# Linear attention and two MLPs on one core: the hidden tile g in two banks of PSUM, its rests on VectorE, three banks for the up-projections

**Profile.** One profiled execution on the slowest core, in us unless ns is written; L12 is line 12 of the kernel. 1 busy time (PEld: TensorE's weight loads), 2 busy tenths in 40 slices (PEclk: granted clock), 3 DMA queues, 4 the chain that ended last, 5 costly groups with the idle time before them and its releaser, 6 DMA issues.

```text
span 999.0 us, 15621 instructions
## 1 busy us (share of the span) xinstructions
PE 984.9 (99%) x5728; PEld 940.3 (94%) x5728; DVE 584.6 (59%) x937; ACT 415.7 (42%) x674; POOL 545.0 (55%) x557
## 2 busy tenths in 40 slices
PE   7999999999999999999999999999999999999998
PEld 6899999989999999999999999999899999999997
DVE  5688777965454454544545456555655555555555
ACT  4877777876455333253333633333321113021110
POOL 4833333599998831645317998999921342531111
PEclk9999999999999999999999999999999999999999
DMA  7222223316779754554542735875985565665531
GB/s 205 75 76 74 81 79 118 118 57 237 257 253 357 293 191 171 204 192 171 190 171 104 271 132 232 302 280 233 357 302 208 200 223 218 222 238 216 190 117 63
DMA packets 45216, 191.77 MB, mean 192 GB/s; under 512 B 22240, under 2 KB 24288, under 8 KB 32096
## 3 DMA queue, kind: packets, MB, share of 16 engines
q1 hardware_dynamic: 45008, 190.72, 53.6%
q10 hardware_dynamic: 144, 0.20, 0.1%
HBM read 134.81 MB, written 56.10 MB: 191 GB/s over the span
## 4 chain that ended last, share of the span: by engine, by line
PE 93%; DVE 2%; POOL 1%; ACT 1%; issue 1%; SPq 1%; DMA 0%; DVEq 0%
PE y_ps L727 20%; PE ab_ps L704 16%; PE y_ps L731 15%; PE d_ps L704 12%; PE b_ps L704 9%; PE a_ps L704 6%; PE num_ps L627 5%; PE proj_ps L578 4%; PE kv_ps L597 4%; PE q_tr_ps L609 1%; POOL x_ops L368 1%; DVE den L1016 1%; PE kv_ps L591 1%; DMA a_raw<-w_in 0%; SPq L451 0%
## 5 line engine op out<-in xcount | busy, mean ns | idle before, releaser
L345 POOL TENSOR_TENSOR g_split<-hid,g_split 128x384 fp32r<-128x384 f32 x168 | 166.4, 1019 | 315.4 <-ACT g_split L945 315.4
L1116 DVE TENSOR_TENSOR x<-y_ps,x 128x384 f32<-128x384 f32 (+1 forms) x258 | 155.4, 604 | 127.1 <-PE y_ps L727 81.0
L727 PE MATMUL y_ps<-g_split,dn_w 128*128 128x384 f32 x1152 | 203.3, 334 | 0.4 <-DVE x L1113 0.4
L727 PEld LDWEIGHTS y_ps<-g_split,dn_w 128*128 128x128 f32 x1152 | 200.0, 188 | 0.7 <-DVE x L1113 0.7
L704 PE MATMUL ab_ps<-x_ops,up_w 128*128 128x384 f32 x900 | 171.2, 335 | 0.0
L704 PEld LDWEIGHTS ab_ps<-x_ops,up_w 128*128 128x128 f32 x900 | 157.9, 188 | 1.3
L731 PE MATMUL y_ps<-dn_w,g_split 128*128 128x512 f32 x648 | 150.0, 390 | 0.0
L731 PEld LDWEIGHTS y_ps<-dn_w,g_split 128*128 128x128 f32 x648 | 121.3, 188 | 24.9 <-issue 0.2
L704 PE MATMUL d_ps<-x_ops,up_w 128*128 128x384 f32 x720 | 144.1, 334 | 0.0
L704 PEld LDWEIGHTS d_ps<-x_ops,up_w 128*128 128x128 f32 x720 | 126.5, 188 | 0.0
L704 PE MATMUL b_ps<-x_ops,up_w 128*128 128x384 f32 x540 | 108.0, 334 | 0.0
(11 more groups left out here) (68 smaller groups left out, 1213.4 us busy)
## 6 DMA issues: line engine op xcount, KB each, us to landing
up_w<-up_kept SPq DMA_DIRECT2D x40, 1792.0 KB, 7.4
up_kept<-up_w SPq DMA_DIRECT2D x20, 1792.0 KB, 9.2
dn_w<-dn_kept SPq DMA_DIRECT2D x28, 1024.0 KB, 4.8
dn_kept<-dn_w SPq DMA_DIRECT2D x14, 1024.0 KB, 6.7
d_raw<-w_out SPq DMA_DIRECT2D x14, 512.0 KB, 4.7
q_in<-q_t SPq DMA_DIRECT2D x8, 576.0 KB, 3.9
out<-x SPq DMA_DIRECT2D x18, 256.0 KB, 6.2
v_one<-v_n SPq DMA_DIRECT2D x32, 128.0 KB, 3.5
```

The costliest lines, as they stand in the source:

```text
L345: nc.gpsimd.tensor_tensor(g_split[:, q % 2, 1, at, :], hid[:, u % 3, at, :], g_split[:, q % 2, 0, at, :].bitcast(F32), ALU.subtract).then_ ...
L727: mm = nc.tensor.matmul(y_ps[:, o % 3, 0:HALF], dn_w[:, q % 2, wp, c, r % KC * P:(r % KC + 1) * P], g, start=c == 0 and m == 0, stop=c == ...
L1116: nc.vector.tensor_tensor(to, of, to, ALU.add).then_inc(y_summed, 1)
```

**Timings so far.**

| | before |
|---|---|
| median of 3 runs | 1000.4 us (1000.21 to 1001.41) |
| the profiled execution, its own time | 1000.82 us |
| its span in the profile | 999.0 us |
| TensorE busy, matmuls (PE) | 984.9 us, 99% |
| VectorE (DVE) busy | 584.6 us, 59% |
| GpSimd (POOL) busy | 545.0 us, 55% |
| ScalarE (ACT) busy | 415.7 us, 42% |

**Task.**

```python
def phi(x):
    proj = np.einsum('bhsd,df->bhsf', x, w_phi)            # 4 x 8 heads, 576 rows, 64 -> 128
    proj = proj - np.max(np.abs(proj), axis=-1, keepdims=True)
    return np.concatenate([np.exp(proj), np.exp(-proj)], axis=-1)
x = (num / den)                                            # attention, reshaped to 2304 tokens x 512
r = np.maximum(x @ w_in, 0.0)                              # 512 -> 2048
x = (r * r) @ w_out                                        # 2048 -> 512
gate = 1.0 / (1.0 + np.exp(-(x @ w_gate)))                 # 512 -> 1536
out = (gate * (x @ w_val)) @ w_out2                        # 1536 -> 512
```

**Patch.**

`g` no longer lies in `hid`: the squares and the gated products are written to `g_ps`, two banks of PSUM, one half of a slice (two tiles of 384 columns) at a time. ScalarE reads the top from there, and VectorE makes the rest from there, one 128x768 instruction for each half in place of GpSimd's two of 128x384. The second half of a slice is written once the rest of the first is made. In the second MLP the first tile is copied from `hid` to `g_ps` by ScalarE (`move_first`). VectorE does the work in `finish`: after results 1 and 3 of the down-projection that runs beside it, or, for the first slice of a block, after the first two additions of the second slice's first unit. The up-projections have three banks: one each for `bank_a`, `bank_b` and `bank_d`, and wait for the unit before in place of the one before that.

```diff
--- before.py
+++ after.py
@@ -54,6 +54,7 @@
     YN = 2 * KC
     ON = TB // P
     OPS = 7
+    YB = 3
     assert 2 * D == P and DF == P and TILES == 9 and KC == 4 and DM == 512 and NB * TB == TOKENS
 
     up_kept = nc.dram_tensor("up_kept", [PREP_UP, P, 2 * OPS * 256], F32, kind="Internal").ap()
@@ -114,14 +115,12 @@
         hid = ctx.enter_context(nc.sbuf_tensor("hid", [P, 3, 4, HALF], F32))
         up_w = (up_w0, up_w1, up_w2)
 
-        ab0_ps = ctx.enter_context(nc.psum_tensor("ab0_ps", [P, 2, 512], F32))
-        b1_ps = ctx.enter_context(nc.psum_tensor("b1_ps", [P, 512], F32))
-        y_ps = ctx.enter_context(nc.psum_tensor("y_ps", [P, 3, 512], F32))
         d_ps = ctx.enter_context(nc.psum_tensor("d_ps", [P, 512], F32))
-        a1_ps = ctx.enter_context(nc.psum_tensor("a1_ps", [P, 512], F32))
-        bank_a = (ab0_ps[:, 0, 0:HALF], a1_ps[:, 0:HALF])
-        bank_b = (ab0_ps[:, 1, 0:HALF], b1_ps[:, 0:HALF])
-        bank_d = (d_ps[:, 0:HALF], d_ps[:, 0:HALF])
+        g_ps = ctx.enter_context(nc.psum_tensor("g_ps", [P, 2, 512], F32))
+        y_ps = ctx.enter_context(nc.psum_tensor("y_ps", [P, YB, 512], F32))
+        b_ps = ctx.enter_context(nc.psum_tensor("b_ps", [P, 512], F32))
+        a_ps = ctx.enter_context(nc.psum_tensor("a_ps", [P, 512], F32))
+        bank_a, bank_b, bank_d = a_ps[:, 0:HALF], b_ps[:, 0:HALF], d_ps[:, 0:HALF]
 
         HALVES = (slice(1, 3), slice(0, 4, 3))
 
@@ -159,7 +158,7 @@
         dn_landed = [sem(f"dn_landed{i}") for i in range(2)]
         diff_set, diff0_set, x_hi, x_lo = sem("diff_set"), sem("diff0_set"), sem("x_hi"), sem("x_lo")
         prod_done, s1_copied, sum_set = sem("prod_done"), sem("s1_copied"), sem("sum_set")
-        a_copied, a_used = sem("a_copied"), sem("a_used")
+        a_copied, a_used, a_moved = sem("a_copied"), sem("a_used"), sem("a_moved")
         relu_set, sq_set, sig_set, gated_set = sem("relu_set"), sem("sq_set"), sem("sig_set"), sem("gated_set")
         g_hi, g_lo = sem("g_hi"), sem("g_lo")
         y_done, y_summed, out_stored = sem("y_done"), sem("y_summed"), sem("out_stored")
@@ -337,13 +336,6 @@
                     r = nc.gpsimd.tensor_tensor(dn_w[:, q % 2, 1, c], d_raw[:, c], dn_w[:, q % 2, 0, c].bitcast(F32),
                                                 ALU.subtract)
                 r.then_inc(dn_lo, 1)
-
-            def g_rest(q, j):
-                u = units_of(q)[-1]
-                at = (1, 2, 0, 3)[j]
-                pool.wait_ge(g_hi, 2 * q + j // 2 + 1)
-                nc.gpsimd.tensor_tensor(g_split[:, q % 2, 1, at, :], hid[:, u % 3, at, :],
-                                        g_split[:, q % 2, 0, at, :].bitcast(F32), ALU.subtract).then_inc(g_lo, 1)
 
             def differ(blk, i):
 
@@ -413,9 +405,6 @@
                     if ends:
                         for i in range(early):
                             x_rest(blk + 1, i)
-                    if n == units_of(q)[-1]:
-                        for j in range(4):
-                            g_rest(q, j)
                     if ends:
                         for i in range(early, OPS):
                             x_rest(blk + 1, i)
@@ -684,24 +673,22 @@
                         pe.wait_ge(up_lo, 2 * n + 1 + i)
                     if u == units_of(q)[0] and p == 0:
                         pe.wait_ge(x_lo, OPS * blk + i + 1)
-                    if i == 0 and u >= 2:
-                        if u - 2 >= U2 and (u - U2) % 2 == 1:
-                            pe.wait_ge(a_used, (u - 2 - U2) // 2 + 1)
+                    if i == 0 and u >= 1:
+                        if u - 1 >= U2 and (u - 1 - U2) % 2 == 1:
+                            pe.wait_ge(a_used, (u - 1 - U2) // 2 + 1)
                         else:
-                            pe.wait_ge(a_copied, u - 1 if u - 2 < U2 else U2 + (u - 2 - U2) // 2 + 1)
-                    if i == 1 and u >= 2:
-                        pe.wait_ge(sum_set, 5 * (u - 2) + 5)
+                            pe.wait_ge(a_copied, u if u - 1 < U2 else U2 + (u - 1 - U2) // 2 + 1)
+                    if i == 1 and u >= 1:
+                        pe.wait_ge(sum_set, 5 * (u - 1) + 5)
                     if i == 2 and u >= 1:
                         pe.wait_ge(sum_set, 5 * u - 1)
-                    if i == 1 and u == 1:
-                        pe.wait_ge(num_copied, HEADS * UNITS - 1)
                     if i == 3:
                         pe.wait_ge(s1_copied, u + 1)
                     if i >= 4:
                         pe.wait_ge(sum_set, 5 * u + i - 3)
                     for k in range(2):
                         for m, (wp, xp) in enumerate(TERMS):
-                            mm = nc.tensor.matmul(bank[u % 2], up_w[u % 3][:, wp, a, k * P:(k + 1) * P],
+                            mm = nc.tensor.matmul(bank, up_w[u % 3][:, wp, a, k * P:(k + 1) * P],
                                                   x_ops[:, i, xp, k, :], start=i < 3 and k == 0 and m == 0,
                                                   stop=k == 1 and m == 2, skip_group_check=True)
                     mm.then_inc(prod_done, 1)
@@ -711,24 +698,24 @@
                     pe.wait_ge(dn_landed[q % 2], 16 * dn_loads(q))
                 else:
                     pe.wait_ge(dn_lo, prepared_dn(q) + 1)
-                pe.wait_ge(g_lo, 4 * q + 2)
+                pe.wait_ge(g_lo, 2 * q + 1)
                 if q == 0:
                     pe.wait_ge(num_copied, HEADS * UNITS)
                 for n in range(YN if q < Q2 else ON):
                     o, r = y_before(q) + n, result(q, n)
                     if r == 0:
-                        pe.wait_ge(g_lo, 4 * q + 4)
-                    if o >= 3:
-                        pe.wait_ge(y_summed, o - 2)
+                        pe.wait_ge(g_lo, 2 * q + 2)
+                    if o >= YB:
+                        pe.wait_ge(y_summed, o - YB + 1)
                     for c in range(2):
                         for m, (wp, gp) in enumerate(TERMS):
                             if q < Q2:
                                 g = g_split[:, q % 2, gp, TILE_OF[c, r // KC], :]
-                                mm = nc.tensor.matmul(y_ps[:, o % 3, 0:HALF], dn_w[:, q % 2, wp, c, r % KC * P:(r % KC + 1) * P],
+                                mm = nc.tensor.matmul(y_ps[:, o % YB, 0:HALF], dn_w[:, q % 2, wp, c, r % KC * P:(r % KC + 1) * P],
                                                       g, start=c == 0 and m == 0, stop=c == 1 and m == 2)
                             else:
                                 g = g_split[:, q % 2, wp, TILE_OF[c, r // 3], r % 3 * P:(r % 3 + 1) * P]
-                                mm = nc.tensor.matmul(y_ps[:, o % 3, :], g, dn_w[:, q % 2, gp, c, :],
+                                mm = nc.tensor.matmul(y_ps[:, o % YB, :], g, dn_w[:, q % 2, gp, c, :],
                                                       start=c == 0 and m == 0, stop=c == 1 and m == 2)
                     mm.then_inc(y_done, 1)
 
@@ -922,14 +909,16 @@
 
             def relu_first(u):
                 act.wait_ge(prod_done, OPS * u + 4)
-                nc.scalar.activation(hid[:, u % 3, 0, :], bank_a[u % 2], ACT.Relu).then_inc(a_copied, 1)
+                nc.scalar.activation(hid[:, u % 3, 0, :], bank_a, ACT.Relu).then_inc(a_copied, 1)
 
             def square(u, j):
                 at = HALVES[j]
                 act.wait_ge(relu_set, 2 * u + j + 1)
                 if j == 1:
                     act.wait_ge(a_copied, u + 1)
-                nc.scalar.activation(hid[:, u % 3, at, :], hid[:, u % 3, at, :], ACT.Square).then_inc(sq_set, 1)
+                if 2 * u + j >= 1:
+                    act.wait_ge(g_lo, 2 * u + j)
+                nc.scalar.activation(g_ps[:, :, 0:HALF], hid[:, u % 3, at, :], ACT.Square).then_inc(sq_set, 1)
 
             def g_top(q, j):
                 u = units_of(q)[-1]
@@ -941,8 +930,15 @@
                 else:
                     act.wait_ge(gated_set, 2 * (q - Q2) + j + 1)
                     if j == 1:
-                        act.wait_ge(a_used, q - Q2 + 1)
-                nc.scalar.copy(g_split[:, q % 2, 0, at, :], hid[:, u % 3, at, :]).then_inc(g_hi, 1)
+                        act.wait_ge(a_moved, q - Q2 + 1)
+                nc.scalar.copy(g_split[:, q % 2, 0, at, :], g_ps[:, :, 0:HALF]).then_inc(g_hi, 1)
+
+            def move_first(q):
+
+                u = units_of(q)[-1]
+                act.wait_ge(a_used, q - Q2 + 1)
+                act.wait_ge(g_lo, 2 * q + 1)
+                nc.scalar.copy(g_ps[:, 0, 0:HALF], hid[:, u % 3, 0, :]).then_inc(a_moved, 1)
 
             def sigmoid_rest(u):
                 act.wait_ge(sum_set, 5 * u + 5)
@@ -950,7 +946,7 @@
 
             def sigmoid_first(u):
                 act.wait_ge(prod_done, OPS * u + 4)
-                nc.scalar.activation(hid[:, u % 3, 0, :], bank_a[u % 2], ACT.Sigmoid).then_inc(a_copied, 1)
+                nc.scalar.activation(hid[:, u % 3, 0, :], bank_a, ACT.Sigmoid).then_inc(a_copied, 1)
 
```

(42 more changed lines are left out.)

**Outcome.** The edit cost 0.92% of the run time.

The changed kernel takes 1009.49 us (median of six runs, 1008.98 to 1011.42) against 1000.44 us (median of six, 999.91 to 1006.94): a ratio of 1.0092, with a 95% interval of 1.0081 to 1.0103. It is slower by about 9 us. The profiled execution took 1008.98 us, with a span of 1007.2 us.

What follows compares the result with a forecast made beforehand. The prediction took TensorE, busy without a gap in both MLPs, as the bound. Its terms, 1000.4 + 2 + 4 + 0.6 + 1, gave about 1008 us, lowered to 1007 for slightly smaller waits; range 1001 to 1014.

Steps and rivals of the forecast that it cites:

- Nothing to win: Both MLPs: TensorE is busy 70.00 of 70 us, so taking away GpSimd's rests removes nothing from the path.
- Waits at the second slice of six blocks: Second slice of each block: third addition ends near 6.9 us, seventh product needs it at 6.2; 0.7 us six times, 4 us.
- Waits of 0.1 us in 21 down-projections of the first MLP: First-MLP down-projections: fifth sum ends near 7.1 us, bank wanted at 7.2; wait 0 to 0.3, say 0.1 each, together 2 us.
- The reciprocals of the first block: First block: the reciprocals still there add about 1 us.
- The fewer banks: Second-MLP blocks: the single bank_b, with a gated product ahead of the last addition, adds perhaps 0.2 us each, 0.6 in the sum.
- the step down from it to 1007: Whole kernel: the terms sum to about 1008 us; the likeliest case, with waits a little smaller, was put at 1007.

**Why the prediction was right, and which terms were wrong.**

The forecast was slower, 1007 us with a range of 1001 to 1014; the change took 1009.49 us against 1000.44.

**The main cause.** A slice's g has two halves, and each is split into a top (g rounded, by ScalarE) and a rest (g minus its top, now by VectorE). In the second slice of each block VectorE, which works in program order, makes the second half's rest before it adds the sum that frees a bank for TensorE, and in five of the six blocks it waits for ScalarE's second top to do so. That top is late because both halves of g pass through the same two banks of PSUM, so that the second half can't be written there until the first rest is made. In the sixth, the first block of the first MLP, a reciprocal stands in the place of the wait. With the second rest made one sum later, and nothing else changed, the kernel took 1005.4 us, 5.2 us over the kernel before in place of 9.05: 3.9 us went with this alone. With VectorE making the same rests from SBUF, on the five old banks, the kernel took 1003.29 us and four of six blocks lost nothing, so VectorE's added work alone doesn't make these waits; the 3 us that it still lost stand in the two other blocks.

**Nothing to win: right.** The forecast began with TensorE being busy without a gap in both MLPs, so that work taken from GpSimd couldn't shorten anything. GpSimd lost 164 us of work, and no block became shorter.

**Waits at the second slice of six blocks, forecast at 4 us: right in mechanism and size.** The chain was told as it ran: first rest, second square, second top, second rest, third sum, seventh product. The six waits are 0.56, 0.62 and 0.62 us in the first MLP and 0.38, 0.55 and 0.38 in the second, 3.1 us together, where 0.7 each was counted. TensorE's slow start, up to 1.33 us from start to end for the next six matmuls where an unbroken row adds 1.04, was not in the sum and adds 1.7 (six times 0.29): 4.8 us in the trace. Making the second rests one sum later gave back only 3.9, because in one block 0.7 us came back as a wait on bank_a.

**Waits of 0.1 us in 21 down-projections of the first MLP, 2 us together: wrong.** There are none. The forecast had the fifth sum end at 7.1 us of a down-projection and TensorE ask for its bank at 7.2, so that its own count left a margin and no wait. In the trace of the changed kernel the two rests end a little sooner than was counted, and the fifth sum, at 6.8 us, ends about 0.4 us before TensorE asks. The step that failed was to turn a margin of a tenth of a microsecond into a wait of a tenth, and to multiply that by 21.

**The reciprocals of the first block, 1 us: mis-sized.** That block lost 1.25 us in all, where its two neighbours lost 1.08 and 0.92. The difference, some 0.2 to 0.3, is all that is left for the reciprocals; no run takes them away.

**What the forecast left out: the first block of the second MLP.** There ScalarE prepares weights between tops and sigmoids, and its casts wait for loads. In one down-projection VectorE waited 2.31 us for a top behind such casts, and TensorE 1.41 us for VectorE. With that down-projection's rests made two results later, on top of the move above, the kernel fell by a further 1.8 us, to 1003.62. The forecast followed ScalarE's queue only where it held nothing but g.

**The fewer banks, forecast at 0.2 us in each second-MLP block for bank_b: right in mechanism, half the size, and not the whole.** A short wait and a slow start at bank_b cost blocks 2 and 3 of the second MLP about 0.4 us each. The single bank_a, left out, costs where its sigmoid stands behind the casts: with the sigmoid put ahead of them, and both moves of the rests kept, the block fell by 0.7 us in the trace, though the times (1003.03 against 1003.62 us) can't confirm it. The kernel before with three banks alone took 1005.46 us. With the sigmoid ahead of the casts its median was 1001.16: six of ten runs near 1001, four from 1006 to 1011. The prices don't add up across kernels. With the banks alone GpSimd still makes the rests, and one of VectorE's gated products took 3.41 us, with a wait of TensorE of 2.0 us behind it; in the changed kernel's profile the longest took 2.13 us, and TensorE didn't wait.

So the total came out partly by luck. The trace of the change has 4.8 us at the second slices (forecast 4), 1.7 in the one down-projection (not forecast; 1.41 and a slow start), 1.2 at bank_b (0.6), 0.6 at bank_a (not forecast; 0.33 and a slow start) and some 0.3 for the reciprocals (1), 8.6 of the 9.1 us that the blocks lost. The sum of the forecast's terms was 1008 us, and the step down from it to 1007 led away from the result. The 2 us in the first MLP's down-projections stood in for the 1.7 that were left out elsewhere. What the runs show by themselves is 3.9 and 1.8 us by moving VectorE's rests; of the other 3.4 the traces place about 2.9, with no run to confirm it, and 0.5 is not placed.

**What to carry to other kernels.**

When work moves to an engine that also frees the bound engine's buffers, ask for each moved instruction what it waits for and what stands behind it in that engine's program; a busy share of 64% says nothing of this. Where two halves share a buffer, the second half's chain starts only when the first is read out, and the delay shows up at whoever waits for the second half in order. An instruction whose result is wanted late belongs behind those whose results are wanted early: two such moves gave back 5.7 of 9 us with no work removed.

**What the runs showed of the hardware.**

- VectorE's product with both inputs in SBUF (128x768) took 0.96 us undisturbed, but up to 2.37 us in the kernel before, 2.13 in the changed one, 3.41 with three banks alone, and 7.95 with three banks and the sigmoid ahead of the casts, each time beside a busy GpSimd. VectorE's rest with one input in PSUM took 0.941 to 0.959 us in all 84 cases, also where GpSimd was busy throughout (624 to 627 us of the changed kernel); with both in SBUF, 0.942 to 2.089. The Trainium skill, page "SBUF — State Buffer", section "Who interferes with whom", says that a VectorE instruction with two SBUF inputs contends with a GpSimd instruction that reads SBUF, while one with at most one SBUF input, outside the modes that use two ports, doesn't; these rows agree. The Trainium skill, the same page, section "Summary: rules for kernel authors", says that the second of the two to issue blocks until the first finishes. The 7.95 us differ: no GpSimd instruction near it took over 1.4 us, so that, if GpSimd is what held it up, VectorE stood back behind several in a row.
- With three banks and the sigmoid ahead of the casts TensorE once waited 6.46 us, until 693.85 us. Its granted clock was 0.84 on the mean from 688 to 692 us, with no matmul running, 0.50, its level of 1.2 GHz, from 692 to 696, 0.81 from 696 to 700, and 1.00 from 700 to 704. The waits of up to 1.41 us in the second MLP of the changed kernel left the clock at 1.00.
- Six matmuls of 384 columns add 1.04 us in an unbroken row. After a wait of 0.1 to 1.0 us the six took 1.28 to 1.33 us from start to end, so that a very short wait costs about 0.3 us beside itself: with three banks alone, blocks 2 and 3 of the second MLP lost 0.4 us each to a wait of 0.1 us.
